# The expert weights' lo parts and the additions to the sums move from GpSimd to VectorE, and the first tile's x split moves behind its last y

### Which function is being tuned?

```python
# linear attention with a decay, 4 x 8 heads, 768 steps, head size 48
f = 1 / (1 + exp(-f_logit))
for t in range(S):
    state = f[t] * state + outer(k[t], v[t])
    y[t] = q[t] @ state
x = y as (3072 tokens, 384)
# four experts, all of them for every token
p = domain_probs / (domain_probs.sum(-1) + 1e-9)
for e in range(4):
    out += p[:, e] * (relu(x @ w1[e]) @ w2[e])      # 384 -> 1024 -> 384
# a last block
result = ((out @ m2w1) * (out @ m2w2)) @ w3 @ w_out
```

### What was edited?

In the list of steps there are now `half_split` (ScalarE's hi part) and `half_low` (the lo part, run by VectorE); the latter is placed at a later spot of the list. VectorE, not GpSimd, makes the additions to the sums, right behind a visit's weightings. The three x splits of the first tile stand behind the tile's last y, where one of the three stood behind the first y. The input planes of tile 1 are loaded one by one behind the levels of tile 0's second unit, instead of six at a time at steps 9 and 12. What GpSimd keeps: the products of f, the diagonal products, the lo parts of w3 x w_out and of x in the last pass.

```diff
@@ -170,7 +170,7 @@
             for li in range(NL):
                 steps.append(("level", t, p0, p1, li))
                 steps.append(("scale", t, p0, p1, li))
-                if 0 < t < NT - 1:
+                if t < NT - 1 and p1 == PAIRS:
                     steps.append(("plane_load", t + 1, li % NHALF, (0, 2, 1)[li // NHALF]))
                 if cut_up:
                     yield "level"
@@ -240,10 +240,8 @@
                             live.remove(unit)
                             continue
                         part += 1
-                        if t == 0 and did == "y":
-                            later.append((part + 1, [("x_split", t, 0)]))
-                        elif t == 0 and did == "tile":
-                            later.append((part, [("x_split", t, 1), ("x_split", t, 2)]))
+                        if t == 0 and did == "tile":
+                            later.append((part, [("x_split", t, k) for k in range(KT)]))
                         yield t, did
 
         def first_weights(steps):
@@ -270,20 +268,22 @@
                     steps.append(("half_load", 0, 0))
                     steps.append(("half_load", 0, 1))
                     steps.append(("v_load", 0))
-                if step in (9, 12):
-                    steps.append(("unit_load", 1, step // 12))
                 if step == 3:
                     steps.append(("probs_load",))
                 if step in (11, 14):
                     steps.append(("half_split", 0, (11, 14).index(step)))
+                if step in (13, 16):
+                    steps.append(("half_low", 0, (13, 16).index(step)))
                 if step == 12:
                     steps.append(("probs_norm",))
                 if step == 16:
                     steps.append(("half_load", 1, 0))
                 run(att)
                 if step == 25:
-                    steps.append(("half_split", 0, 2))
-                    steps.append(("half_split", 0, 3))
+                    for piece in (2, 3):
+                        steps.append(("half_split", 0, piece))
+                    for piece in (2, 3):
+                        steps.append(("half_low", 0, piece))
                     steps.append(("half_load", 1, 1))
                 for _ in range(W34_AFTER_PART.get(step + 1, 0)):
                     run(weights)
@@ -295,7 +295,7 @@
             steps.append(("p_load", 0))
 
         def second_part(steps, att):
-            to_go, hold = 0, False
+            to_go, hold, low_to_come = 0, False, []
 
             def split_early(u):
 
@@ -333,6 +333,9 @@
                     elif u + 1 == CHANGED[1] and ft == FT - 1:
                         steps.append(("x_split", 1, 1))
                         steps.append(("x_split", 1, 2))
+                    if g == E:
+                        steps.extend(low_to_come)
+                        low_to_come.clear()
                     if g == E and ft == 0 and t == 0:
                         steps.append(("attention_over",))
                     for which in range(1 if g < E else 2):
@@ -344,11 +347,16 @@
                         piece("second", s - LAG, m)
                         if m == 0 and within:
                             steps.append(("h_low", s))
+                        if m == 1:
+                            steps.extend(low_to_come)
+                            low_to_come.clear()
                     if (s - LAG) % FT == FT - 1:
                         steps.append(("tile_sums", (s - LAG) // FT))
                         hold = False
                 elif within:
                     steps.append(("h_low", s))
+                    steps.extend(low_to_come)
+                    low_to_come.clear()
                 if not within:
                     continue
                 if ft == 2 and u - 1 in LEFT:
@@ -368,6 +376,7 @@
                 at, steps_here = s - first_visit(PASS_OF[u]) * FT, len(PASSES[PASS_OF[u]][1]) * FT
                 if at < SPLITS:
                     steps.append(("half_split", seq + 1, at))
+                    low_to_come.append(("half_low", seq + 1, at))
                 before_last = PASS_OF[u] == len(PASSES) - 2
                 if before_last:
                     if at in (SPLITS - 1, SPLITS):
@@ -380,6 +389,7 @@
                         steps.append(("half_load", seq + 2, (at - first_load + 2) // 2))
                     if at >= steps_here - SPLITS:
                         steps.append(("half_split", seq + 2, at - (steps_here - SPLITS)))
+                        low_to_come.append(("half_low", seq + 2, at - (steps_here - SPLITS)))
                     if at == steps_here - 3:
                         steps.append(("half_load", seq + 3, 0))
                     if at == steps_here - 1:
@@ -607,8 +617,9 @@
                 if t >= 2:
                     for half in range(NHALF):
                         w.wait_ge(y_state_done[half], t - 1)
-
-                    w.wait_ge(level_done[0], level_value(t - 1, 2 * (0, 2, 1).index(plane) + h))
+                if t:
+
+                    w.wait_ge(level_done[lane_of_half(t - 1, NHALF - 1)], level_value(t - 1, 2 * (0, 2, 1).index(plane) + h))
                 loaded = (f_loaded, q_loaded, k_loaded)[plane][h]
                 eng.dma_start(fqk[t % 2][0:ROWS, plane, h * NP:(h + 1) * NP, :], att_in[plane, t, h]).then_inc(loaded, 16)
 
@@ -633,9 +644,7 @@
             eng.dma_start(eye[:, :], eye_in).then_inc(eye_loaded, 16)
 
             for what, *index in STEPS:
-                if what == "unit_load":
-                    unit_load(*index)
-                elif what == "plane_load":
+                if what == "plane_load":
                     plane_load(*index)
                 elif what == "v_load":
                     t, = index
@@ -759,31 +768,12 @@
                     w.wait_ge(qk_scaled[ln], scaled_value(t, size))
                     w.wait_ge(f_product[ln], scaled_value(t, size // 2))
                     eng.tensor_tensor(f[:, :, 1, last], f[:, :, 0, last], f[:, :, 1, last], ALU.mult).then_inc(f_product[ln], 1)
-                elif what == "half_split":
-                    seq, piece = index
-                    hi, lo = w_half[seq % 2]
-                    cols = slice(piece * SPLIT_W, (piece + 1) * SPLIT_W)
-                    w.wait_ge(w_hi, SPLITS * seq + piece + 1)
-                    eng.tensor_tensor(lo[:, cols], raw[:, cols], hi[:, cols].bitcast(F32), ALU.subtract).then_inc(w_split, 1)
                 elif what == "w34_split":
                     piece, = index
                     cols = slice(piece * SPLIT_W, (piece + 1) * SPLIT_W)
                     w.wait_ge(w34_hi_done, piece + 1)
                     eng.tensor_tensor(w34_lo[:, cols], raw[:, cols], w34_hi[:, cols].bitcast(F32),
                                       ALU.subtract).then_inc(w34_lo_done, 1)
-                elif what == "tile_sums":
-                    u, = index
-                    if u in ADDED:
-                        for m in range(KT):
-                            i = added_value(u, m)
-                            w.wait_ge(weighted_done, i)
-                            if u in TAKEN_UP:
-                                w.wait_ge(x2_loaded, 16 * (TAKEN_UP.index(u) + 1))
-                            elif u - 1 in BEGUN:
-                                w.wait_ge(*sums_taken(u - 1, m))
-                            else:
-                                w.wait_ge(summed, added_value(u - 1, m))
-                            eng.tensor_tensor(x2[:, m, :], weighted[:, m, :], x2[:, m, :], ALU.add).then_inc(summed, 1)
                 elif what == "x_split" and index[0] >= X_SECOND:
                     i, kt = index
                     hi, lo = x_r[i % 2]
@@ -1011,6 +1001,12 @@
                     hi, lo = x_r[i % 2]
                     w.wait_ge(x_hi_done, tile_value(i, kt))
                     eng.tensor_tensor(lo[:, kt, :], x_raw[:, kt, :], hi[:, kt, :].bitcast(F32), ALU.subtract).then_inc(x_lo_done, 1)
+                elif what == "half_low":
+                    seq, piece = index
+                    hi, lo = w_half[seq % 2]
+                    cols = slice(piece * SPLIT_W, (piece + 1) * SPLIT_W)
+                    w.wait_ge(w_hi, SPLITS * seq + piece + 1)
+                    eng.tensor_tensor(lo[:, cols], raw[:, cols], hi[:, cols].bitcast(F32), ALU.subtract).then_inc(w_split, 1)
                 elif what == "probs_norm":
                     w.wait_ge(probs_loaded, 16)
                     eng.tensor_reduce(probs_sum[:, :], probs_sb[:, :, :], AX_X, ALU.add).then_inc(probs_step, 1)
@@ -1060,6 +1056,16 @@
                         if i > KT:
                             w.wait_ge(summed, i - KT)
                         eng.tensor_tensor(weighted[:, m, :], acc[m][:, :], p_bc[u % 2][:, :], ALU.mult).then_inc(weighted_done, 1)
+                    for m in range(KT if u in ADDED else 0):
+                        i = added_value(u, m)
+                        w.wait_ge(weighted_done, i)
```

(7 more changed lines are left out.)

### What does the profiler show before the change?

How to read it: one execution, slowest core, us unless ns; L and a number is a source line. 1 busy time by engine, 2 the same in 40 slices (tenths; PEclk the granted TensorE clock), 3 DMA queues, 4 the chain that set the end, 5 groups by cost and what they waited for, 6 DMA issues and landing times.

```text
span 1301.1 us, 26218 instructions
## 1 busy us (share of the span) xinstructions
PE 1268.4 (97%) x11842; PEld 1030.3 (79%) x11842; DVE 515.2 (40%) x699; ACT 336.9 (26%) x560; POOL 296.2 (23%) x219
## 2 busy tenths in 40 slices
PE   8889999999899899999999999999999999999998
PEld 5557878788787788888888888888888888888887
DVE  5645555664674766322222222222221232222222
ACT  1232433414314313212211221122223222222221
POOL 2214423314424320003111321132314301001000
PEclk9989999999899999999999999999999999999999
DMA  9944535336335312102221322142423010010000
GB/s 292 244 143 140 163 104 163 114 112 194 85 114 175 107 60 82 54 32 102 82 81 57 129 81 81 57 130 82 129 81 121 25 49 25 25 49 25 25 25 25
DMA packets 57519, 125.65 MB, mean 97 GB/s; under 512 B 5760, under 2 KB 30464, under 8 KB 57408
## 3 DMA queue, kind: packets, MB, share of 16 engines
q1 hardware_dynamic: 57280, 123.78, 30.0%
q10 hardware_dynamic: 128, 0.20, 0.1%
HBM read 97.96 MB, written 24.43 MB: 94 GB/s over the span
## 4 chain that ended last, share of the span: by engine, by line
PE 92%; DVE 4%; issue 2%; ACT 1%; SPq 0%; DMA 0%; POOL 0%; DVEq 0%
PE hps L1076 12%; PE acc L1076 12%; PE hps L1078 12%; PE hps L1077 12%; PE acc L1078 12%; PE acc L1077 12%; PE ring L1100 5%; PE acc L1173 3%; PE ring L1078 3%; PE ring L1076 3%; PE ring L1077 3%; DVE faded L954 1%; DVE states L957 1%; PE ring L1147 1%; PE ring L1161 1%
## 5 line engine op out<-in xcount | busy, mean ns | idle before, releaser
L1036 DVE SCALAR_TENSOR_TENSOR h_lo<-hps,h_hi 128x512 fp32r<-128x512 f32 x192 | 132.6, 691 | 424.8 <-ACT h_hi L891 424.8
L1076 PE MATMUL hps<-x_hi,w_half_hi 128*128 128x512 f32 x720 | 284.8, 396 | 1.7 <-DVE h_lo L1036 1.6
L1078 PE MATMUL hps<-x_hi,w_half_lo 128*128 128x512 f32 x720 | 280.9, 390 | 1.3 <-issue 1.3
L1077 PE MATMUL hps<-x_lo,w_half_hi 128*128 128x512 f32 x720 | 280.6, 390 | 0.0
L891 ACT ACTIVATE h_hi<-hps 128x512 fp32r<-128x512 f32 x192 | 114.9, 598 | 588.7 <-PE hps L1078 588.6
L1076 PE MATMUL acc<-h_hi,w_half_hi 128*128 128x512 f32 x576 | 227.6, 395 | 0.0
L1077 PE MATMUL acc<-h_lo,w_half_hi 128*128 128x512 f32 x576 | 224.9, 390 | 0.0
L1078 PE MATMUL acc<-h_hi,w_half_lo 128*128 128x512 f32 x576 | 224.8, 390 | 0.0
L767 POOL TENSOR_TENSOR w_half_lo<-raw,w_half_hi 128x768 fp32r<-128x768 f32 x72 | 133.8, 1863 | 217.7 <-ACT w_half_hi L883 217.7
L1076 PEld LDWEIGHTS hps<-x_hi,w_half_hi 128*128 128x128 f32 x720 | 135.2, 188 | 32.9 <-issue 2.3
L1078 PEld LDWEIGHTS hps<-x_hi,w_half_lo 128*128 128x128 f32 x720 | 135.3, 188 | 28.4
(11 more groups left out here) (87 smaller groups left out, 1265.6 us busy)
## 6 DMA issues: line engine op xcount, KB each, us to landing
raw<-w SPq DMA_DIRECT2D x32, 768.0 KB, 4.6
fqk<-att_in SPq DMA_DIRECT2D x36, 448.0 KB, 5.4
x_dram<-x SPq DMA_DIRECT2D x17, 768.0 KB, 3.7
x_raw<-y_dram SPq DMA_DIRECT2D x15, 768.0 KB, 4.4
x<-x_dram SPq DMA_DIRECT2D x11, 768.0 KB, 4.4
p_bc<-probs_dram SPq DMA_DIRECT2D x24, 256.0 KB, 4.7
qn_sb<-qn_in SPq DMA_DIRECT2D x24, 192.0 KB, 4.4
kn_sb<-kn_in SPq DMA_DIRECT2D x24, 192.0 KB, 4.7
```

The lines of the kernel that those rows point to most:

```text
L1036: eng.scalar_tensor_tensor(lo[:, :], hps[s % 2][:, :], 0.0, hi[:, :].bitcast(F32), ALU.max, ALU.subtract).then_inc(h_lo_done, 1)
L1076: eng.matmul(bank, l_hi, r_hi, start=start, stop=False)
L1077: eng.matmul(bank, l_hi, r_lo, start=False, stop=False)
L1078: return eng.matmul(bank, l_lo, r_hi, start=False, stop=stop)
```

### What were the times without the change?

| | |
|---|---|
| median of 3 runs | 1304.33 us (1302.16 to 1310.38) |
| the profiled execution: time / span | 1303.2 us / 1301.1 us |
| busy: TensorE matmul / VectorE / ScalarE / GpSimd | 1268.4 / 515.2 / 336.9 / 296.2 us |
| TensorE busy, 0 to 100 us / 100 to 460 us | 86.8 us / 344.2 us |
| TensorE busy, 460 to 1000 us / 1000 to 1301 us | 539.7 us / 297.7 us |
| GpSimd: lo part of a weight piece (L767) / an addition (L786) | 72 x 1863 ns / 54 x 1377 ns |
| VectorE: weighting of a result block, from PSUM (L1062) | 680 ns |
| VectorE's longest wait for the hi part of x, between 60 and 100 us | 9.8 us |

### Faster or slower?

New time over old: 0.989, so faster.

| | before | after |
|---|---|---|
| median | 1307.88 us (6 runs, 1302.16 to 1310.38) | 1292.93 us (6 runs, 1290.77 to 1295.13) |
| the profiled execution: time / span | 1303.2 / 1301.1 us | 1291.54 / 1289.6 us |
| TensorE busy / not busy in the span | 1268.4 / 32.7 us | 1266.5 / 23.1 us |
| VectorE / GpSimd busy | 515.2 / 296.2 us | 589.3 / 91.2 us |

The ratio of the times is 0.989 (95% interval 0.9869 to 0.9912): 1.1% faster. The median of before moved from 1304.33 us with three runs to 1307.88 us with six, so the difference of the medians, 15.0 us, is larger than that of the two profiled executions, 11.7 us.

A forecast was written before the change was run, and what follows sets the result against it. The prediction took TensorE to bound the kernel, with gains left only in the attention stage. Its terms summed as 1304.3 - 4 - 4 + 1 = 1297.3 us; it forecast 1297 us, 1288 to 1305 us in 8 cases of 10.

The forecast's parts named there:

- both mechanisms: First tile's x split holding up VectorE's states, and GpSimd's two-input SBUF operations slowing VectorE's: 4 us expected from each.
- a change of under 1%: Forecast outcome for the whole kernel: time within 1% of before, chance 0.75.
- the case with 0.18: Forecast outcome for the whole kernel: faster by over 1%, chance 0.18.
- nothing is to be had behind 460 us: Behind 460 us TensorE is busy practically without a gap, so nothing VectorE or GpSimd does there can shorten the run.
- The early x split: First tile: VectorE's wait for a transfer ahead of the second half's states leads to TensorE's 5.1 us wait; 4 us go.
- GpSimd's two-input operations hold VectorE's up: Attention stage: both engines get in each other's way in SBUF, state steps taking 716 against 356 ns; 4 us go.
- The three other waits for states: Attention stage: TensorE's waits for VectorE's state chain besides the 5.1 us one, 8.5 us together; half expected to go, 4 us.
- The added work costs 1 us of new waits: Before 460 us, lo pieces and additions stand ahead of scales and states in VectorE's queue; 1 us of new waits.
- additions in bursts could cost 15 us: Attention stage: additions ahead of the next scale stall TensorE at some ten visits by 1.5 us each, giving 1311 us.
- The spread loads of tile 1 change nothing: Tile 1 loads, spread over the levels of tile 0, were taken as no change.

### Why was the prediction right, and where its sizes were off?

The kernel takes 1292.93 us, 0.989 of before (0.9869 to 0.9912); 1297 us were predicted, with 1288 to 1305 us as the range. The direction and both mechanisms were right; the gain, 7 us by the prediction, is 15.0 us by the medians and 11.7 us between the two profiled executions. So a change of under 1%, to which the prediction gave its largest chance (0.75), was not what came: 1.1% faster falls in the case with 0.18, though the interval reaches down to 0.9%. Two causes carry the gain. The x split of the first tile, placed behind the tile's last y and nothing else changed, makes 8.6 us (1298.1 against 1306.68 us, ratio 0.9941, 0.9912 to 0.9969): VectorE no longer holds up the states that TensorE waits for. The lo parts and additions moved from GpSimd to VectorE, and nothing else changed, make 6.1 us (1300.61 us, ratio 0.9953, 0.9931 to 0.9975): GpSimd's operations no longer stretch VectorE's. The product of the two ratios is 0.9894, practically the whole; which cause is the larger, the intervals don't say.

- "TensorE bounds the kernel, nothing is to be had behind 460 us." Nothing in the traces speaks against it. TensorE is busy for 239.73 us of the 240 us from 460 to 700 us before and after, although VectorE's busy time from 700 to 1000 us rose from 78.6 to 111.8 us.
- "The early x split: of TensorE's wait of 5.1 us, 4 us go." This is the step that failed, by size. The whole wait went, and the term should have been larger than the wait: during it the granted clock fell to 0.50, the level of 1.2 GHz, and it was back at 1.00 only some 4 us after the wait had ended. With the later split alone the clock is at 1.00 right through this stretch, the work behind it comes some 6.5 us earlier, and the time is 8.6 us less. That the granted clock follows how busy the engine has been is what the Trainium skill says in "TensorE: Matmul & The Clock Gate", section "What's actually happening"; these traces agree, with 0.50 behind the idle stretch and 1.00 where it was filled.
- "GpSimd's two-input operations hold VectorE's up: 4 us." The mechanism is shown. A state step that began inside a GpSimd subtraction took 1.87 us instead of 0.36 us and ended 0.21 us behind it; with the work moved no step is above 0.361 us; and unused subtractions put on GpSimd beside the kernel after bring steps of up to 1.01 us back and take the time to 1309.05 us. The three other waits for states fell from 8.5 to 5.6 us, so by 2.9 us and not by half. What the prediction did not count is TensorE's wait of 1.6 us for the lo part of h, which VectorE made late because it stood behind stretched steps: it is gone with the work moved, and still there with the later split alone. Together that is 4.5 us of waits. The part measured 6.1 us (3.3 to 9.0 us by the interval), so what lies above 4.5 us is not located and may be noise.
- What was left out: the mean granted clock of a run, averaged over its span. It isn't the same from run to run. Over 35 runs of the kernel before, from 0.983 to 0.993, a line through the times falls by 1.3 us for each 0.001. Before had 0.9901 on average over these runs, the kernel after 0.9937 over its six, which by that line is an estimated 4.7 us. This is no third cause beside the two above, it is part of what they measured: the stretch at 0.50 that begins in the first tile's wait, some 6.8 us of 1301 us, takes 0.0026 off the average by itself (an estimate), about what the later split alone gave back, 0.0024. The profiled execution of before, with 0.992, was faster than its median, and so were its first three runs with 1304.33 us. With the later split alone the average was 0.9925, with GpSimd's work moved alone 0.9912, with the unused subtractions on GpSimd 0.9897: it went up where TensorE's idle gaps went. That the gaps made the clock is shown for the one of 5.1 us and is only argued for the rest.
- "The added work costs 1 us of new waits; additions in bursts could cost 15 us." The work was sized rightly: 113 us were estimated, and 72 lo parts of 1076 ns and 54 additions of 683 ns are 114 us. The masked copies on VectorE, for which TensorE waited 0.2 us before, cost it 2.0 us after, but 0.9 us of this comes from a late transfer ahead of them and not from the added work; that leaves 0.9 us, as predicted. Behind 100 us, where all additions lie, TensorE waits 0.3 us for masked copies, so the bursts of additions did not stall it, and the way to a slower kernel that the prediction named did not come.
- "The spread loads of tile 1 change nothing." No change is seen: alone, 1307.33 us against 1306.68 us, ratio 0.9998 (0.9975 to 1.0021), so not more than some 3 us either way.

What stays open is the share of each operation moved. With the lo parts of the weights alone back on GpSimd the kernel takes 1295.24 us, with the additions alone back 1295.77 us; the intervals of the ratios, 0.989 to 0.9935 and 0.9886 to 0.9933, both hold the 0.989 of the kernel with neither.

### What carries over to other kernels?

Before work is moved to GpSimd because it is idle, look at whether VectorE's operations in the same stretch have two SBUF inputs: here a step of 0.36 us took up to 2 us beside a GpSimd subtraction of 1.8 us, and 114 us more on VectorE cost less than 207 us on GpSimd, by 6.1 us of the kernel's time: VectorE had idle time, and the chain that TensorE waits for ran on it. Compare the mean duration of one shape in stretches where GpSimd works and where it doesn't; a difference is the sign.

A step that waits for a transfer, placed in an in-order queue ahead of work that is ready, can leave TensorE without work: here a wait of 9.85 us on VectorE became one of 5.1 us on TensorE, and some 4 us of work at the lower clock came behind it. So a gap can cost more than its length. Look at the granted clock behind it, and compare kernels over many runs with their mean granted clocks beside them.

### What did the runs show of the hardware that was not expected?

- In one idle stretch of TensorE of 5.1 us, up to 77.55 us, the granted clock fell to 0.50, and it was at 1.00 again between 81 and 82 us; with the stretch filled the work behind it came some 6.5 us earlier.
- Unused subtractions, put on GpSimd in place of the work that it gave up and in shorter pieces (1054 and 886 ns instead of 1863 and 1377 ns), had VectorE's state steps at up to 1.01 us instead of 1.98 us. So here the longest delay of a VectorE operation goes by the length of one GpSimd operation; the mean state addition was still 514 ns, against 585 ns in the kernel before and 358 ns in the kernel after.
- Runs of one and the same kernel, with no change at all, differed by 1.3 us for each 0.001 of mean granted clock, over a range of 0.010.
